# Two-layer kernel after attention: the second layer's x tile in two transfers, its pair sums in other steps, their loads and stores issued by GpSimd

**Trace summary.** How to read it: one execution, slowest core, us unless ns; L and a number is a source line. 1 busy time by engine, 2 the same in 40 slices (tenths; PEclk the granted TensorE clock), 3 DMA queues, 4 the chain that set the end, 5 groups by cost and what they waited for, 6 DMA issues and landing times.

```text
span 889.9 us, 17660 instructions
## 1 busy us (share of the span) xinstructions
PE 879.8 (99%) x6633; PEld 871.6 (98%) x6633; DVE 611.2 (69%) x1284; ACT 455.6 (51%) x1102; POOL 349.7 (39%) x348
## 2 busy tenths in 40 slices
PE   9999999999999999999999999998999999999998
PEld 8999999999999999999999999998999999999998
DVE  6677437657466376474555768866778799999983
ACT  6776444544534445435335547764767853444430
POOL 7888368878778597596551000000000000000000
PEclk9999999999999999999999999998999999999999
DMA  7665462542523422433104235455577754444441
GB/s 207 192 192 149 101 157 65 116 118 64 130 78 80 128 62 74 122 85 72 33 1 124 81 121 185 178 205 222 213 239 242 243 175 141 140 137 140 140 119 48
DMA packets 121940, 118.27 MB, mean 133 GB/s; under 512 B 40960, under 2 KB 101888, under 8 KB 121856
## 3 DMA queue, kind: packets, MB, share of 16 engines
q1 hardware_dynamic: 121696, 117.01, 44.8%
q10 hardware_dynamic: 160, 0.15, 0.1%
HBM read 78.97 MB, written 38.15 MB: 132 GB/s over the span
## 4 chain that ended last, share of the span: by engine, by line
PE 89%; DMA 6%; DVE 2%; SPq 1%; issue 0%; ACT 0%; POOL 0%; DVEq 0%; POOLq 0%
PE pY L1182 23%; PE pH L1177 21%; PE pY L1306 10%; PE pY L1277 6%; PE pH L1306 4%; PE pS L992 4%; PE pO L1306 3%; PE pS L1306 3%; PE pH L1277 3%; PE pO L1277 3%; DMA w_early<-w_out 2%; PE pS L1277 2%; PE pS L995 2%; DMA w_out_sums<-w_early 2%; PE pO L1062 1%; DMA w_raw<-w_out_sums 1%
## 5 line engine op out<-in xcount | busy, mean ns | idle before, releaser
L1182 PE MATMUL pY<-g_hl,w_hl 128*128 128x288 f32 x1536 | 234.9, 298 | 0.1
L1177 PE MATMUL pH<-x_hl,w_hl 128*128 128x288 f32 x1428 | 212.7, 297 | 0.0
L1182 PEld LDWEIGHTS pY<-g_hl,w_hl 128*128 128x128 f32 x1536 | 211.5, 189 | 1.1 <-issue 0.3
L1177 PEld LDWEIGHTS pH<-x_hl,w_hl 128*128 128x128 f32 x1428 | 196.5, 189 | 0.2 <-DVE act L1789 0.2
L538 POOL TENSOR_TENSOR g_hl<-act,g_hl 128x288 fp32r<-128x288 f32 x112 | 90.6, 809 | 97.9 <-ACT g_hl L1344 97.8
L1789 DVE SCALAR_TENSOR_TENSOR act<-act,pH 128x288 f32<-128x288 f32 x128 | 57.4, 449 | 71.6 <-ACT act L1398 70.7
L1344 ACT ACTIVATE g_hl<-act 128x288 fp32r<-128x288 f32 x128 | 56.8, 444 | 86.2 <-DVE act L1789 86.1
L1398 ACT ACTIVATE act<-pH 128x288 f32<-128x288 f32 x128 | 52.8, 414 | 92.0 <-PE pH L1177 82.7
L1306 PE MATMUL pY<-w_hl,g_hl 128*128 128x256 f32 x720 | 97.3, 283 | 0.0
L1277 PE MATMUL pY<-x_hl,w_hl 128*128 128x384 f32 x456 | 89.9, 340 | 4.3 <-DVE g_even L2085 4.3
L2332 POOL TENSOR_TENSOR weighted<-p_rows,v_loc 128x896 f32<-128x896 f32 x54 | 91.2, 1692 | 4.4 <-issue 2.9
(11 more groups left out here) (234 smaller groups left out, 1518.3 us busy)
## 6 DMA issues: line engine op xcount, KB each, us to landing
g_loaded<-g_scratch SPq DMA_DIRECT2D x36, 512.0 KB, 3.7
vd_f<-vp SPq DMA_DIRECT2D x64, 144.0 KB
g_scratch<-g_even SPq DMA_DIRECT2D x24, 384.0 KB, 3.3
g_scratch<-g_odd SPq DMA_DIRECT2D x24, 384.0 KB, 2.7
qk_f<-qk SPq DMA_DIRECT2D x31, 292.0 KB, 3.3
v_loc<-vp SPq DMA_DIRECT2D x24, 240.0 KB, 4.8
score_bands<-act SPq DMA_DIRECT2D x42, 114.8 KB, 2.4
x_scratch<-y_sb SPq DMA_DIRECT2D x8, 576.0 KB, 3.5
```

What stands on the lines that cost most here:

```text
L1177: last = pe.matmul(pH[:, f % 2, 0:T1], w_in(wp, f)[:, c, :], x1[:, par, mp, c, :], start=c + n == 0, stop=c == C - 1 and n == 2)
L1182: last = pe.matmul(pY[:, c, 0:T1], w_out(wp, f)[:, c * P:(c + 1) * P], g_hl[:, f % RING, mp, 0:T1], start=f + n == 0, stop=f == NF - 1 and ...
```

**Starting point.**

| | before |
|---|---|
| median of 3 runs (lowest to highest) | 892.66 us (892.13 to 892.81) |
| the profiled execution's own time | 891.68 us |
| its span in the profile | 889.9 us |
| TensorE busy | 879.8 us (99%) |
| VectorE / ScalarE / GpSimd busy | 611.2 / 455.6 / 349.7 us |
| GpSimd busy from 530 to 880 us | 0.0 us |
| TensorE's wait for `g_even` ahead of the product in pO | 0.9 us, once |
| transfers of the x tile (1536 KB) | issued at 528.4 and 591.5 us, 8.2 and 8.8 us to landing |
| issues of `w_early` loads after the second x tile | 594.07, 606.82, 614.69, 622.54, 631.31 us |
| stretch of the 24 steps | about 530 to 712 us |

**Task.**

```python
def _moe_ref(x, w_in, w_out):
    h = x @ w_in
    g = h * (1.0 / (1.0 + np.exp(-h)))
    return (g @ w_out).astype(np.float32)

def _moe2_ref(x, w_in, w_out, s, b):
    h = x @ w_in
    r = np.maximum(h, 0.0)
    g = s * (r * r) + b
    return (g @ w_out).astype(np.float32)

# q, k, v: (4, 8, 576, 64); w_in: (512, 2048); w_out: (2048, 512); all float32
x = attention(q, k, v)            # coarse part plus local part, (2304, 512)
x = _moe_ref(x, w_in1, w_out1)
out = _moe2_ref(x, w_in2, w_out2, s, b)
```

**Change tried.** x's tile is loaded in two halves (channels 0 and 1, then 2 and 3), in steps n = 2 and 3 of a tile in place of one transfer in step 1 or 10, each half with its own semaphore. The rounds of pair sums stand in steps 6, 9, 11, 12, 13, 14, 17 and 20 in place of 6, 9, 10, 11, 12, 13, 14 and 17, and their loads and stores are issued by GpSimd in a loop of their own, in place of SyncE at fixed places of its order. The high and low parts of the second matrix's first five pairs are made later: the raw high part at "d" in place of "c", the low parts in the step behind. The sums of g's groups 1 and 2 are made one step later, and the two places in which they are kept are exchanged.

```diff
--- before.py
+++ after.py
@@ -176,14 +176,13 @@
 W_SUM_LOW_AT = {(i - 2, "c"): i for i in range(3, PAIRS)}
 IN_STEPS = 5
 for _k in range(PAIRS, PAIRS + IN_STEPS):
-    W_RAW_HIGH_AT[_k + 10, "c"] = W_SUM_HIGH_AT[_k + 10, "d"] = _k
-    W_RAW_LOW_AT[_k + 10, "c"] = _k
-    W_SUM_LOW_AT[_k + 11, "b" if _k > PAIRS else "c"] = _k
-
-
-W_EARLY_AT = [(6, "c"), (9, "c"), (10, "c"), (11, "c"), (12, "c"), (13, "c"), (14, "c"), (17, "c")]
-
-G_SUMS_AT = {(18, "b"): 0, (20, "c"): 1, (21, "c"): 2}
+    W_RAW_HIGH_AT[_k + 10, "d"] = W_SUM_HIGH_AT[_k + 10, "d"] = _k
+    W_RAW_LOW_AT[_k + 11, "b"] = W_SUM_LOW_AT[_k + 11, "c" if _k < PAIRS + IN_STEPS - 1 else "b"] = _k
+
+
+W_EARLY_AT = [(n, "c") for n in (6, 9, 11, 12, 13, 14, 17, 20)]
+
+G_SUMS_AT = {(18, "b"): 0, (21, "c"): 1, (22, "c"): 2}
 G_RAW_HIGH_AT, G_SUM_HIGH_AT = {(18, "b"): 0, (23, "c"): 1}, {(18, "c"): 0, (23, "c"): 1}
 G_RAW_LOW_AT, G_SUM_LOW_AT = {(18, "c"): 0, (23, "c"): 1}, {(19, "b"): 0, (23, "c"): 1}
 
@@ -285,8 +284,8 @@
         p53_kept = place("p53_kept", REST + 78336, [P, TH])
         p1_kept = place("p1_kept", REST + 79872, [P, TH])
         w_early = place("w2_early", REST - 1024, [P, 4, 2 * P])
-        early = {1: place("g2_early_1", REST - 1024, [P, 4, GROUP, P]),
-                 2: place("g2_early_2", REST + 36864, [P, 4, GROUP, P])}
+        early = {1: place("g2_early_1", REST + 36864, [P, 4, GROUP, P]),
+                 2: place("g2_early_2", REST - 1024, [P, 4, GROUP, P])}
         xs_f = place("x2_raw", REST + 6144, [P, XSLOTS, 2, CH, TH])
         xs = place("x2_hl", REST + 6144, [P, XSLOTS, 2, CH, TH], F32R)
         x_tile = place("x2_tile", REST + 55296, [P, C, TP])
@@ -451,7 +450,7 @@
             l.y_evac = sem(f"y_evac{n}")
         x2_stored = sem("x2_stored")
         first_x_loaded = [sem("first_x2_loaded_0"), sem("first_x2_loaded_1")]
-        x_tile_loaded = sem("x2_tile_loaded")
+        x_tile_loaded = [sem("x2_tile_loaded_0"), sem("x2_tile_loaded_1")]
         x2_summed = sem("x2_summed")
         x2_high = sem("x2_high")
         x2_low = sem("x2_low")
@@ -821,15 +820,16 @@
                     sp.dma_start(xs_f[:, x_slot(0, XORDER.index(3)), 1], block_of(1, 1)).then_inc(first_x_loaded[1], 16)
                     sp.dma_start(xs_f[:, x_slot(0, XORDER.index(2)), 1], block_of(1, 0)).then_inc(first_x_loaded[1], 16)
 
-                def load_x2(t):
-
-                    if t == 1:
+                def load_x2(t, part):
+
+                    if t == 1 and part == 0:
                         sp.wait_ge(p2_done, 1)
                         sp.wait_ge(x2_stored, 16 * N1)
-                    else:
+                    elif part == 0:
                         sp.wait_ge(x2_high, SEVEN * t)
                         sp.wait_ge(x2_low, SEVEN * t)
-                    sp.dma_start(x_tile[:], x2_v[:, :, t * TP:(t + 1) * TP]).then_inc(x_tile_loaded, 16)
+                    chunks = slice(part * CH, (part + 1) * CH)
+                    sp.dma_start(x_tile[:, chunks], x2_v[:, chunks, t * TP:(t + 1) * TP]).then_inc(x_tile_loaded[part], 16)
 
                 def load_factors(k):
 
@@ -860,19 +860,6 @@
                     for target, block in zip(targets, blocks):
                         sp.dma_start(target, block).then_inc(loaded, 16)
 
-                def load_early(i):
-                    if i == 0:
-                        sp.wait_ge(w2_summed, 4 * PAIRS)
-                    else:
-                        sp.wait_ge(early_stored, 16 * i)
-                    for n in range(2):
-                        sp.dma_start(w_early[:, 2 * n:2 * n + 2], w_out_v[1][2 * i + n].rearrange(
-                            "p (d k) -> p d k", d=2)).then_inc(early_loaded, 16)
-
-                def store_early(i):
-                    sp.wait_ge(early_summed, 4 * i + 4)
-                    sp.dma_start(w_sums_d[i].rearrange("p (m k) -> p m k", m=4), w_early[:]).then_inc(early_stored, 16)
-
                 def store_even(n):
                     t, i = step(n)
                     sp.wait_ge(even_ready, n + 1)
@@ -918,22 +905,15 @@
                 for n in range(STEPS):
                     if 1 <= n <= 3:
                         load_factors(PAIRS - 4 + n)
-                    if n == 1:
-                        load_x2(1)
-                    if n == PAIRS + 2:
-                        load_x2(2)
                     if n >= 2:
                         store_odd(n - 2)
-                    if (n - 1, "c") in W_EARLY_AT and W_EARLY_AT.index((n - 1, "c")) + 1 < len(W_EARLY_AT):
-                        load_early(W_EARLY_AT.index((n - 1, "c")) + 1)
+                    for t in range(1, NU):
+                        if n - (t - 1) * PAIRS in (2, 3):
+                            load_x2(t, n - (t - 1) * PAIRS - 2)
                     if n == 17:
                         load_group(0)
                     if n >= 1:
                         store_even(n - 1)
-                    if n == 5:
-                        load_early(0)
-                    if (n, "c") in W_EARLY_AT:
-                        store_early(W_EARLY_AT.index((n, "c")))
                     if n in (18, 19):
                         load_group(n - 17)
                     if n > STEPS - PAIRS:
@@ -1558,7 +1538,7 @@
                     elif t == 0:
                         sc.wait_ge(first_x_loaded[0 if r == 1 else 1], 32)
                     else:
-                        sc.wait_ge(x_tile_loaded, 16 * t)
+                        sc.wait_ge(x_tile_loaded[0 if r == 1 else 1], 16 * t)
                     if t >= 2 and k == 0:
                         sc.wait_ge(p4_done, PAIRS * (t - 1))
                     elif t and k:
@@ -2000,8 +1980,8 @@
 
                     if t == 0 and k < 2:
                         ve.wait_ge(first_x_loaded[k], 32)
-                    if t and k == 0:
-                        ve.wait_ge(x_tile_loaded, 16 * t)
+                    if t and k < 2:
+                        ve.wait_ge(x_tile_loaded[k], 16 * t)
                     if t >= 2 and k == 0:
                         ve.wait_ge(x2_high, SEVEN * t)
                         ve.wait_ge(x2_low, SEVEN * t)
@@ -2104,9 +2084,9 @@
                     raw = g_in[:, g % 2]
                     ve.wait_ge(g2_loaded[g % 2], 16 * (g // 2 + 1))
                     if g == 1:
+                        ve.wait_ge(p4_done, STEPS - PAIRS)
+                    elif g == 2:
                         ve.wait_ge(early_stored, 16 * PAIRS)
-                    elif g == 2:
-                        ve.wait_ge(p4_done, STEPS - PAIRS)
                     else:
                         slot_free(ve, g)
                     a11, a12, a21, a22 = raw[:, :, 0, 0:P], raw[:, :, 1, 0:P], raw[:, :, 0, P:TD], raw[:, :, 1, P:TD]
@@ -2389,6 +2369,22 @@
                 for t in range(1, N1 - 1):
                     tile1(t, prepared(t))
 
+                def load_early(i):
+                    if i == 0:
+                        gp.wait_ge(w2_summed, 4 * PAIRS)
+                    else:
+                        gp.wait_ge(early_stored, 16 * i)
+                    for n in range(2):
+                        gp.dma_start(w_early[:, 2 * n:2 * n + 2], w_out_v[1][2 * i + n].rearrange(
+                            "p (d k) -> p d k", d=2)).then_inc(early_loaded, 16)
+
+                def store_early(i):
+                    gp.wait_ge(early_summed, 4 * i + 4)
+                    gp.dma_start(w_sums_d[i].rearrange("p (m k) -> p m k", m=4), w_early[:]).then_inc(early_stored, 16)
+
+                for i in range(PAIRS):
+                    load_early(i)
+                    store_early(i)
 
 
 # ---- launch: one core ----
```

**Predicted.** TensorE was taken to bound the kernel, so only its waits and slow stretches could be won. Terms -6.2 - 1.5 + 2.6 = -5.1 us gave 887.5 us, taken as 887.2 us, range 884.0 to 891.0.

**Outcome.** About level: a run takes 0.28% less time than it did.

The changed kernel takes 890.06 us (median of 7 runs, 887.51 to 891.43), the kernel before, run again beside it, 892.03 us (median of 7, 891.21 to 892.81). The medians differ by 1.97 us. The ratio is 0.9972, with a 95% interval of 0.9960 to 0.9983: faster by about 0.0028 x 892 = 2.5 us, a little less than half of the 5.5 us that were forecast. The profiled execution of the changed kernel is its slowest one, 891.43 us with a span of 889.6 us, so its trace shows the costs at their upper end.

What follows compares the result with a forecast made beforehand.

Steps and rivals of the forecast that it cites:

- Step 1: Round in step 10: its `w_early` load, late behind the x tile, gets a step more; TensorE wins 6.2 us.
- Step 2: Second-matrix halves, made just when their load lands, are made later; this saves 1.5 us of TensorE's smaller waits.
- Step 3: Rounds in steps 11 to 14: GpSimd's issue adds 0.5 us to each leg; 2.6 us of new waits beyond slack.
- Step 4: TensorE's new waits are short and 0.9 us waits lowered no clock; so 887.2 us taken, not 887.5 us.
- The rival with the most weight on the other side: Rounds in steps 11 to 14: GpSimd adds 2 us per leg, 11.6 us past slack, about 896.6 us; slower 0.10.

**Why the prediction was right in its direction and too large in its size.**

**The main cause.** The changed kernel wins about 7.6 us and gives back about 5.1 us of it. It wins because no load for the pair sums of step 10 lands behind the 1536 KB x tile any more, and because the second matrix's high and low parts are made later, when their data is there. It gives back because GpSimd issues the transfers of `w_early`: with SyncE issuing them again and all else as changed the kernel took 884.79 us, ratio 0.9915 to the kernel before, against 0.9972 for the changed one. The difference is 0.0057 x 892 = 5.1 us, or about 3 to 7 us by the two intervals. The time of 890.06 us still fell inside the stated range, 0.9 us from its slow end.

**Step 1, the late load of step 10 is won back: 6.2 us. Right.** Before, TensorE waited 3.2 us at 601 us and ran 100 matmuls in 23.3 us in place of 136. In the changed kernel the same window holds 130, and 137 with the transfers issued by SyncE. What is missing from the 130 is a wait of 0.8 us for the round in step 12. The change empties step 10 and loads the tile in halves; no run did one without the other, so which of the two won it stays open.

**Step 2, the later high and low parts of the second matrix save 1.5 us. Right.** With these parts alone put back to their old places the kernel took 1.7 us more by the ratios (891.93 us; the intervals overlap a little), and VectorE's waits for ScalarE's high parts were back at 7.7 us between 650 and 712 us, from none. TensorE's waits in that part were 1.8 us before, 0.3 us after and 2.1 us with the parts put back.

Both steps together were forecast at 7.7 us, and the changed kernel with SyncE's issue gained 0.0085 x 892.76 = 7.6 us. Its interval runs from 5.8 to 9.5 us, so that the two agree to 0.1 us is luck.

**Step 3, issue by GpSimd adds 0.5 us to each leg and costs 2.6 us of new waits. This step failed in its size: the term was half of what was measured, 5.1 us.** GpSimd issued no transfer in the kernel before, so no row bore the 0.5 us. Three parts of the term were off:

- The round, from store to store. The forecast had 7.9 + 1.0 = 8.9 us, against a step of 7.2 us that measures 7.28 us. Rounds issued by SyncE took 7.87 and 7.94 us, by GpSimd 9.45 us (the kernel before with that one change). Most of the surplus is in the store leg. From issue of the store to issue of the load it is 609.16 - 606.55 = 2.61 us by SyncE and 609.21 - 605.42 = 3.79 us by GpSimd. Another 0.3 us passes between the last sum and GpSimd's store, which SyncE issues within 0.02 us. From issue of the load to the first sum the two are alike, 3.68 us by SyncE and 3.81 us by GpSimd.
- Longer store legs, for which the forecast had nothing. In the changed kernel two rounds took 10.70 and 11.26 us. Their store legs took 4.50 and 5.75 us, and the load leg of the first took 4.35 us. Why is not shown. SyncE's stores of g were issued in between, at 608.64 and 618.14 us, but they do not explain it alone: they stand at the same distances (0.79 and 2.72 us) behind the next store of `w_early`, at 628.61 us, whose leg took 3.78 us. These are SyncE's issues beside the legs of 5.75 and 3.78 us:

```profile
618.14 0.32 SPq L871 DMA_DIRECT2D g_scratch<-g_odd  x1
620.07 0.80 SPq L866 DMA_DIRECT2D g_scratch<-g_even  x1
629.40 0.32 SPq L871 DMA_DIRECT2D g_scratch<-g_odd  x1
631.32 0.32 SPq L866 DMA_DIRECT2D g_scratch<-g_even  x1
```

In the kernel before with GpSimd's issue alone the store leg beside the whole x tile, issued 2.55 us ahead of it, took 599.88 - 591.56 = 8.32 us. In the kernel before, SyncE's load behind that tile took 602.56 - 594.07 = 8.49 us. So in this case a transfer of GpSimd's was about as late beside SyncE's large one as one of SyncE's behind it.

- The slack, the time by which VectorE may be late before TensorE waits. It is 2.5 us in a plain step: 5.71 us of VectorE's idle time cost TensorE 3.2 us before, and 3.32 us cost 0.8 us after. In steps 13 and 14 VectorE also makes x sums of 0.95 us each, and there 5.12 us cost 3.7 us, so the slack was 1.4 us. The forecast used 2.5 us for all of them.

**Step 4, the new waits are short and lower no clock. Wrong in the trace.** The wait of 3.7 us was followed by 6.8 us at the lower level of TensorE's clock, 1.2 GHz, as the wait of 3.2 us was before; 6.8 us at half speed lose 3.4 us. With the waits of 0.8 and 3.7 us that makes 7.9 us in this execution, the slowest of the seven; the 5.1 us above are from all of them. Waits of 0.8 and 0.9 us were followed by none. This is no fixed part of the loss: in two of the seven executions of the changed kernel the mean granted clock was 1.00, and they took 890.06 and 890.83 us, no less than the median of the seven. No trace shows where those two lost their time.

**The rival with the most weight on the other side** was a GpSimd issue of 2 us a leg, with a time of about 896.6 us. The mechanism was right and its price too high: it added 4 us to a round, and 9.45 - 7.87 = 1.6 us were measured. The mechanism outweighed all gains where five rounds in steps in a row met it and nothing else was changed: the kernel before with GpSimd's issue alone took 898.3 us, 5.9 us slower.

**The drift itself was shown by giving each round two steps.** With the rounds in every second step, still issued by GpSimd, the kernel took 883.29 us, ratio 0.9898 (0.9875 to 0.9921), VectorE had no idle time ahead of a pair sum, and TensorE waited 0.3 us for `g_even`. So in this kernel GpSimd's longer round cost TensorE nothing that the trace shows once it was shorter than the 14.6 us to the next one.

**What makes GpSimd's store leg longer is only partly seen.** GpSimd's own issue of the store takes 0.54 us when VectorE's `TENSOR_SCALAR` on `g_odd` comes later, and 0.88 us each time that operation starts 0.09 us after the issue does, as here in the changed kernel (timelines of GpSimd and VectorE):

```profile
637.81 0.88 POOL L2383 DMA_DIRECT2D w_out_sums<-w_early  x1 [4.35 <-DVE w_early L2022]
```

```profile
637.90 0.67 DVE L2081 TENSOR_SCALAR g_odd<-g_odd,sb_col 128x768 f32<-128x768 f32 x1
```

The Trainium skill, page "SBUF — State Buffer", section "SBUF: two separate sides", says that GpSimd can't write the descriptors of its transfers while VectorE runs an operation in a mode that uses the shared port pair. The 0.34 us and their timing agree: the issue ends at 638.69 us, 0.12 us after VectorE's operation. No run here changed VectorE's operation, so it is not shown. The Trainium skill, page "DMA: Bandwidth & Descriptors", section "Specifications", gives about 1 us to the first byte for GpSimd's transfers and 0.6 us for SyncE's. The 1.2 us that the store leg gains here are more than that difference. About half of them come with the longer issue: in the four kernels with GpSimd's issue, 10 of 13 store legs with an issue of 0.88 us took 3.77 to 3.81 us, and 8 of 15 with an issue of 0.54 us took 3.18 to 3.21 us, against SyncE's 2.61 us. Another 0.3 us is GpSimd's delay from the landing of the store to the issue of the load, 0.02 us for SyncE. What the rest is, and why some legs take up to 5.75 us, stays open.

**To carry to other kernels.**

A ring of one buffer (load, work in place, store, load again) has a period of its own: add up its legs, with the issuer's cost in them, and compare it with the distance between its uses. If it is longer, the lateness adds up use by use until the slack is gone, and moving the first late use can just move the hole. Before moving transfers to another issuer, ask which of them are in such a chain. Here the change back to SyncE took the kernel from 890.06 to 884.79 us, and spacing the rounds alone, at no cost in work, to 883.29 us; the intervals of the two overlap.

**Not expected of the hardware.**

- The store leg of 512 KB, from its issue to the issue of the load behind it, took 2.61 us by SyncE and 3.2 to 3.8 us by GpSimd in the shortest rounds. The load leg was 3.68 us by SyncE and 3.81 us by GpSimd.
- The same store by GpSimd took 4.50 and 5.75 us in two rounds of the changed kernel, 3.78 us in the next one beside the same transfers of 384 KB by SyncE, and 8.32 us beside the x tile of 1536 KB.
- GpSimd's issue of the store took 0.88 us where VectorE's `TENSOR_SCALAR` of 0.67 us started 0.09 us behind it. Where that operation started 0.15 us behind it (681.16 and 681.31 us in the changed kernel), the issue took 0.54 us and VectorE's operation 0.76 us.
- After waits of 3.2 and 3.7 us TensorE's granted clock was 0.50 for 6.8 us, and it stayed at 1.00 after waits of 0.8 and 0.9 us. After a wait of 3.96 us, in the kernel before with GpSimd's issue alone, it was 0.51 for 3.4 us only, and 0.99 behind that.
